# A token mix by seven products: weight sums made by accumulating transfers, one evacuation per stage, and a new order of the token groups

## The edit

The buffer of a stage now goes on through the products: the block of product 0 is loaded, then the blocks for products 0, 1 and 2 are added to it one after the other by transfers that accumulate in the buffer, issued from GpSimd, each after `w_lo` of the stage before it in the chain; product 4 goes on from 3 likewise. GpSimd does no arithmetic on weights or z; VectorE adds z. Products 0 to 2 of the groups are interleaved (groups 0, 1, 2, then 3, 4). TensorE signals once per stage, and VectorE evacuates the three banks with one instruction, product 0 with two (to two blocks of Y), since product 2 no longer goes on in the banks of product 0. Signs of some sums and of the residual change accordingly. The theta stages of later chunks go from 8 + 4r to 7 + 5r. Part of the tail's loads and splits move by a few stages. Changed counts in semaphore waits of the same kind are left out.

```diff
--- before
+++ after
@@ -43,26 +43,43 @@
 
 
 
+
 PRODUCTS = 7
-STEPS = [(q, g) for g in range(TG) for q in (0, 1, 2)] + [
+STEPS = [(q, g) for gs in ((0, 1, 2), (3, 4)) for q in (0, 1, 2) for g in gs] + [
     (3, 0), (3, 1), (4, 0), (4, 1), (3, 2), (3, 3), (4, 2), (4, 3), (3, 4), (5, 0), (4, 4), (6, 0),
     (5, 1), (5, 2), (6, 1), (6, 2), (5, 3), (5, 4), (6, 3), (6, 4)]
 PER = len(STEPS)
 STAGES = [(c, q, g) for c in range(CHUNKS) for q, g in STEPS]
 NS = len(STAGES)
-STARTS = (0, 1, 3, 5)
+STARTS = (0, 1, 2, 3, 5)
 A11, A12, A21, A22 = range(4)
-LOADED = {0: (A11, A21), 1: (A22,), 2: (A12,), 3: (A22,), 4: (A21,), 5: (A11,), 6: (A12,)}
+BASE = {0: A11, 3: A22, 5: A11, 6: A12}
+ADDED = {0: A21, 1: A22, 2: A12, 4: A21}
+GOES_ON = {1: 0, 2: 1, 4: 3}
 RAWS = 5
 WRING = 3
 ZRING = 4
 
-LOADS, FIRST, ADDS = [], [], []
-for s, (_, q, _) in enumerate(STAGES):
-    FIRST.append(len(LOADS))
-    ADDS.append((ADDS[-1] if ADDS else 0) + (KC if q in (0, 1, 2, 4) else 0))
-    for second, blk in enumerate(LOADED[q]):
-        LOADS.append((s, blk, second))
+
+
+LOADS, SLOT, USE, SUMS, AFTER, EVACS, LAST_READ = [], [], [], [], [], [], []
+_of, _sums, _stage = {}, [0] * RAWS, {}
+for s, (c, q, g) in enumerate(STAGES):
+    if q in BASE:
+        LAST_READ.append(s)
+        LOADS.append(s)
+        _of[c, q, g] = len(LOADS) - 1
+    else:
+        _of[c, q, g] = _of[c, GOES_ON[q], g]
+    _stage[c, q, g] = s
+    LAST_READ[_of[c, q, g]] = s
+    USE.append(_of[c, q, g])
+    SLOT.append(USE[s] % RAWS)
+    if q in ADDED:
+        _sums[SLOT[s]] += 1
+    SUMS.append(_sums[SLOT[s]])
+    AFTER.append(_stage[c, GOES_ON[q], g] if q in GOES_ON else None)
+    EVACS.append((EVACS[-1] if EVACS else 0) + (2 if q == 0 else 1))
 
 LAST_USE = {}
 for s, (c, q, _) in enumerate(STAGES):
...
@@ -88,7 +105,7 @@
 def theta_stage(n, r):
     if n in (2, 3):
         return 11 * (n - 2) + 4 + 3 * r
-    return conv_stage(n, 0) + 8 + 4 * r
+    return conv_stage(n, 0) + 7 + 5 * r
 
 
 def angle_stage(n, r):
...
@@ -145,7 +162,8 @@
         def sem(name):
             return top.enter_context(nc.semaphore(name))
 
-        bank = [top.enter_context(nc.psum_tensor(f"bank{b}", [P, 512], F32)) for b in range(8)]
+        psum = top.enter_context(nc.psum_tensor("bank", [P, 8, 512], F32))
+        bank = [psum[:, b] for b in range(8)]
 
         Y = sb(top, "Y", [P, TILES, SEQ])
         ident = sb(top, "ident", [P, P])
...
@@ -289,22 +307,12 @@
                     sp.wait_ge(conv_tap, CONV * (n - 1 if n == 2 else n))
                 sp.dma_start(dst[:], xin[n // 2, group_pair(n)]).then_inc(x_loaded[k], 16)
 
-            def load_w(s):
-                c, q, g = STAGES[s]
-                for n in range(FIRST[s], FIRST[s] + len(LOADED[q])):
-                    if n >= RAWS:
-                        user, _, second = LOADS[n - RAWS]
-                        uq = STAGES[user][1]
-                        if second:
-                            sp.wait_ge(w_added, ADDS[user])
-                        else:
-                            sp.wait_ge(wl_ready, user + 1)
-                            if uq in (0, 1):
-                                sp.wait_ge(w_added, ADDS[user + 1])
-                            if uq == 3:
-                                sp.wait_ge(w_added, ADDS[user + 2])
-                    sp.dma_start(w_raw[:, n % RAWS].rearrange("p k n -> p (k n)"),
-                                 w_tok[c, g, LOADS[n][1]]).then_inc(w_loaded[n % RAWS], 16)
+            def load_w(n):
+                c, q, g = STAGES[LOADS[n]]
+                if n >= RAWS:
+                    sp.wait_ge(wl_ready, LAST_READ[n - RAWS] + 1)
+                sp.dma_start(w_raw[:, n % RAWS].rearrange("p k n -> p (k n)"),
+                             w_tok[c, g, BASE[q]]).then_inc(w_loaded[n % RAWS], 16)
 
             def store_z(n, r):
                 sp.wait_ge(product, 2 * (KC * n + r + 1))
...
@@ -390,56 +400,23 @@
 
         @block.gpsimd
         def _(pool):
-            def add_w(s):
-                q = STAGES[s][1]
-                if q not in (0, 1, 2, 4):
-                    return
-                own = FIRST[s] % RAWS
-                pool.wait_ge(w_loaded[own], 16 * (FIRST[s] // RAWS + 1))
+            def sum_w(s):
+                c, q, g = STAGES[s]
+                slot = SLOT[s]
                 if q == 0:
-                    other = (FIRST[s] + 1) % RAWS
-                    pool.wait_ge(w_loaded[other], 16 * ((FIRST[s] + 1) // RAWS + 1))
-                elif q == 4:
-                    other = FIRST[s - 2] % RAWS
-                    pool.wait_ge(w_loaded[other], 16 * (FIRST[s - 2] // RAWS + 1))
+                    pool.wait_ge(w_loaded[slot], 16 * (USE[s] // RAWS + 1))
                 else:
-                    other = FIRST[s - 1] % RAWS
-                    pool.wait_ge(w_added, ADDS[s - 1])
-                for k in range(KC):
-                    mine, its = w_raw[:, own, k], w_raw[:, other, k]
-                    if q == 0 or q == 1:
-                        nc.gpsimd.tensor_tensor(mine, mine, its, ALU.subtract).then_inc(w_added, 1)
-                    elif q == 2:
-                        nc.gpsimd.tensor_tensor(mine, its, mine, ALU.subtract).then_inc(w_added, 1)
-                    else:
-                        nc.gpsimd.tensor_tensor(mine, mine, its, ALU.add).then_inc(w_added, 1)
-
-            def add_z(c, q):
-                if q in (0, 4):
-                    pool.wait_ge(z_loaded[0], 16 * (3 * c + (1 if q == 0 else 2)))
-                else:
-                    pool.wait_ge(zl_ready, PRODUCTS * c + (1 if q == 1 else 2))
-                pool.wait_ge(z_loaded[1], 16 * (5 * c + {0: 1, 1: 2, 3: 4, 4: 5}[q]))
-                op = ALU.add if q == 1 else ALU.subtract
-                for k in range(KC):
-                    nc.gpsimd.tensor_tensor(z_raw[:, 0, k], z_raw[:, 0, k], z_raw[:, 1, k], op).then_inc(z_added, 1)
+                    pool.wait_ge(wl_ready, AFTER[s] + 1)
+                nc.gpsimd.dma_start(w_raw[:, slot].rearrange("p k n -> p (k n)"), w_tok[c, g, ADDED[q]],
+                                    accum_op=ALU.add).then_inc(w_summed[slot], 16)
 
             pool.wait_ge(soft, 7 + TP)
             for j in range(TILES):
                 for a in range(0, SEQ, SEQ // 4):
                     nc.gpsimd.memset(Y[:, j, a:a + SEQ // 4], 0.0).then_inc(zeroed, 1)
-            for s in range(2):
-                add_w(s)
-            add_z(0, 0)
-            add_w(2)
-            add_z(0, 1)
             for s in range(NS):
-                if s + 3 < NS:
-                    add_w(s + 3)
-                for c in range(CHUNKS):
-                    for q in Z_ADD:
-                        if PER * c + Z_ADD[q] == s:
-                            add_z(c, q)
+                if STAGES[s][1] in ADDED:
+                    sum_w(s)
 
             pool.wait_ge(acc_free, done)
             for n, zero in enumerate((w1_l[64:P, 2], w1_l[0:64, 3], w2_y[:, 0, :, 64:P], w2_y[:, 1, :, 0:64])):
...
@@ -452,14 +429,13 @@
         def _(act):
             def w_hi(s):
                 q = STAGES[s][1]
-                own = FIRST[s] % RAWS
-                if q in (0, 1, 2, 4):
-                    act.wait_ge(w_added, ADDS[s])
+                if q in ADDED:
+                    act.wait_ge(w_summed[SLOT[s]], 16 * SUMS[s])
                 else:
-                    act.wait_ge(w_loaded[own], 16 * (FIRST[s] // RAWS + 1))
+                    act.wait_ge(w_loaded[SLOT[s]], 16 * (USE[s] // RAWS + 1))
                 if s >= WRING:
-                    act.wait_ge(acc_ready, TP * (s - WRING + 1))
-                nc.scalar.activation(w_h[:, s % WRING], w_raw[:, own], ACT.Copy).then_inc(wh_ready, 1)
+                    act.wait_ge(acc_ready, s - WRING + 1)
+                nc.scalar.activation(w_h[:, s % WRING], w_raw[:, SLOT[s]], ACT.Copy).then_inc(wh_ready, 1)
 
             def turn(m, b=6):
                 act.wait_ge(theta_ready, m + 1)
...
@@ -732,30 +710,49 @@
 
             def w_lo(s):
                 dve.wait_ge(wh_ready, s + 1)
-                vec.tensor_tensor(w_l[:, s % WRING], w_raw[:, FIRST[s] % RAWS], w_h[:, s % WRING].bitcast(F32),
+                vec.tensor_tensor(w_l[:, s % WRING], w_raw[:, SLOT[s]], w_h[:, s % WRING].bitcast(F32),
                                   ALU.subtract).then_inc(wl_ready, 1)
+
+            def add_z(c, q):
+                if q in (0, 4):
+                    dve.wait_ge(z_loaded[0], 16 * (3 * c + (1 if q == 0 else 2)))
+                else:
+                    dve.wait_ge(zl_ready, PRODUCTS * c + (1 if q == 1 else 2))
+                dve.wait_ge(z_loaded[1], 16 * (5 * c + {0: 1, 1: 2, 3: 4, 4: 5}[q]))
+                vec.tensor_tensor(z_raw[:, 0], z_raw[:, 0], z_raw[:, 1],
+                                  ALU.add if q == 1 else ALU.subtract).then_inc(z_added, 1)
 
             def evacuate(s):
                 _, q, g = STAGES[s]
                 n = width(g)
```

(88 more changed lines are left out.)

## The program it belongs to

```python
w = softmax(weight)                              # 8 heads x 7 taps
x = causal_conv(x, w)
theta = x @ w_theta
zr, zi = x * cos(theta), x * sin(theta)
u = x + einsum('ts,bsd->btd', w_tok_r, zr) + einsum('ts,bsd->btd', w_tok_i, zi)
x = u + maximum(u @ w_ch, 0.0)
u = x + (x.T @ U @ V).T
out = u + maximum(u @ w_ch1, 0.0) @ w_ch2
```

## Baseline

| | before |
|---|---|
| time, median of 3 (lowest to highest) | 3000.33 us (2996.26 to 3001.62) |
| profiled execution: its time, its span | 2998.16 us, 2996.4 us |
| busy over the span: TensorE, VectorE, ScalarE, GpSimd | 2784.1, 2411.9, 1007.4, 1180.8 us |
| 1000 to 2000 us: TensorE, VectorE, ScalarE, GpSimd | 942.78, 870.47, 324.95, 489.57 us |
| granted clock: 100-200, 200-400, 400-1000, 1000-2000, 2000-2350 us | 0.90, 0.97, 0.99, 0.98, 1.00 |
| transfer engines' busy share, 1000 to 2000 us | 0.47 |

### Profiler output for the unedited kernel

How to read it: one execution, slowest core, us unless ns; L and a number is a source line. 1 busy time by engine, 2 the same in 40 slices (tenths; PEclk the granted TensorE clock), 3 DMA queues, 4 the chain that set the end, 5 groups by cost and what they waited for, 6 DMA issues and landing times.

```text
span 2996.4 us, 38901 instructions
## 1 busy us (share of the span) xinstructions
PE 2784.1 (93%) x14491; PEld 2668.8 (89%) x14491; DVE 2411.9 (80%) x3169; ACT 1007.4 (34%) x1349; POOL 1180.8 (39%) x824
## 2 busy tenths in 40 slices
PE   2689999899999999998999999998999999999999
PEld 2679889899899898898998998988999998999999
DVE  7878889889988988898889889889777885656665
ACT  3233333233333333332333332333322243334343
POOL 5732743735626527437356265365283000000000
PEclk7899999999999999999999999999999999999999
DMA  3434544545455345345454444453454100000000
GB/s 138 158 130 154 182 140 173 182 162 182 142 188 186 133 173 182 140 173 180 163 174 149 165 157 171 169 175 135 170 194 147 50 1 11 36 28 26 35 28 32
DMA packets 102797, 397.99 MB, mean 133 GB/s; under 512 B 10704, under 2 KB 28784, under 8 KB 102512
## 3 DMA queue, kind: packets, MB, share of 16 engines
q1 hardware_dynamic: 102640, 395.89, 37.6%
HBM read 356.92 MB, written 38.93 MB: 132 GB/s over the span
## 4 chain that ended last, share of the span: by engine, by line
PE 49%; DVE 37%; issue 9%; ACT 4%; DMA 1%; DVEq 0%; POOL 0%; ACTq 0%; SPq 0%; POOLq 0%
DVE attn L679 10%; DVE w_l L735 9%; PE bank L1008 9%; PE bank L1009 9%; PE bank L1007 9%; DVE Y L750 8%; ACT w_h L462 2%; DVE z_op L730 2%; PE bank L1100 2%; PE bank L977 2%; PE bank L1103 2%; PE bank L1104 2%; PE bank L1102 2%; DVE attn L676 2%; PE bank L1101 2%
## 5 line engine op out<-in xcount | busy, mean ns | idle before, releaser
L1007 PE MATMUL bank<-w_h,z_op 128*128 128x424 f32 (+1 forms) x3465 | 1245.2, 359 | 70.0 <-DVE Y L750 45.4
L1008 PE MATMUL bank<-w_l,z_op 128*128 128x424 f32 (+1 forms) x3465 | 1238.4, 357 | 0.0
L1009 PE MATMUL bank<-w_h,z_op 128*128 128x424 f32 (+1 forms) x3465 | 1236.1, 357 | 0.0
L462 ACT ACTIVATE w_h<-w_raw 128x1272 fp32r<-128x1272 f32 x385 | 486.5, 1265 | 1129.3 <-PE bank L1009 1092.9
L735 DVE TENSOR_TENSOR w_l<-w_raw,w_h 128x1272 fp32r<-128x1272 f32 x385 | 645.6, 1677 | 146.1 <-ACT w_h L462 145.9
L1007 PEld LDWEIGHTS bank<-w_h,z_op 128*128 128x128 f32 x3465 | 658.9, 190 | 98.2 <-issue 54.9
L1008 PEld LDWEIGHTS bank<-w_l,z_op 128*128 128x128 f32 x3465 | 658.1, 190 | 17.5
L750 DVE TENSOR_TENSOR Y<-bank,Y 128x424 f32<-128x424 f32 (+1 forms) x990 | 532.1, 586 | 175.3 <-PE bank L1009 174.6
L1009 PEld LDWEIGHTS bank<-w_h,z_op 128*128 128x128 f32 x3465 | 657.4, 190 | 16.5
L411 POOL TENSOR_TENSOR w_raw<-w_raw 128x424 f32<-128x424 f32 x330 | 484.3, 1495 | 285.6 <-DMA w_raw<-in_w_tok 279.4
L415 POOL TENSOR_TENSOR w_raw<-w_raw 128x424 f32<-128x424 f32 x165 | 255.5, 1581 | 378.9 <-DMA w_raw<-in_w_tok 378.9
(11 more groups left out here) (111 smaller groups left out, 2918.2 us busy)
## 6 DMA issues: line engine op xcount, KB each, us to landing
w_raw<-in_w_tok SPq DMA_DIRECT2D x440, 636.0 KB, 4.8
z_raw<-z_out SPq DMA_DIRECT2D x88, 576.0 KB, 4.0
z_out<-zf SPq DMA_DIRECT2D x66, 384.0 KB, 3.1
x_win<-in_xin SPq DMA_DIRECT2D x22, 585.0 KB, 6.0
out<-res SPq DMA_DIRECT2D x22, 576.0 KB, 2.8
v_raw<-in_v SPq DMA_DIRECT2D x11, 144.0 KB, 2.6
w_raw<-in_w SPq DMA_DIRECT2D x1, 1536.0 KB, 6.6
w_raw<-in_w SPq DMA_DIRECT2D x1, 576.0 KB, 7.9
```

Source lines behind the costliest of these rows:

```text
L462: nc.scalar.activation(w_h[:, s % WRING], w_raw[:, own], ACT.Copy).then_inc(wh_ready, 1)
L1007: mm(o, zh, wh, start=(k == 0 and not goes_on), stop=False, skip_group_check=goes_on)
L1008: mm(o, zh, wl, start=False, stop=False, skip_group_check=goes_on)
L1009: last = mm(o, zl, wh, start=False, stop=(k == KC - 1), skip_group_check=goes_on)
```

## Timing with the edit

Faster: a run takes 4.6% less time than it did.

| | before | after |
|---|---|---|
| time, median (lowest to highest) | 3000.97 us (2996.26 to 3007.60) | 2862.52 us (2859.61 to 2866.35) |
| ratio, 95% interval | | 0.9538, 0.9515 to 0.9561 |
| profiled execution: its time, its span | 2998.16 us, 2996.4 us | 2859.61 us, 2857.8 us |
| the mix, first to last stage matmul | 65.5 to 2367.7 us | 66.3 to 2231.9 us |

The change makes the kernel faster by 138 us, 4.6%. Nearly all of it lies in the token mix, which is 2302 us long before and 2165 us after. The two lines that follow are the view by windows, over the mix alone, first of the kernel before; the columns are length, busy us of TensorE, its weight loads, VectorE, ScalarE and GpSimd (with instructions), then granted clock, transfer engines' share and GB/s.

A forecast was written before the change was run, and what follows sets the result against it. The prediction took TensorE to set the pace in the token mix, held up by waits for VectorE: 3000 - 95 (waits) - 20 (clock) + 20 (new waits) = 2905 us, range 2835 to 3010.

The forecast's parts named there:

- TensorE sets the pace, and its idle time and clock are what can be won: Token mix, 1000 to 2000 us: TensorE busy 943 of 1000 us; to be won, 107.6 us of waits, about 40 of clock.
- VectorE gets 80 + 130 us back: Split and convolution step on VectorE: with GpSimd's 1180 us of arithmetic gone, some 80 + 130 us expected back.
- The z sums: The 44 z sums were to add about 60 us to VectorE.
- What VectorE saves by the merged evacuation: Three evacuations (1.76 us) become one (1.45 us): 385 x 0.3 = 116 us saved, against 80 us for evacuating the first sum twice.
- the clock: Granted clock 0.97 to 0.99 in the mix: about 40 us of full-speed time, of which 20 us were taken as gain.
- The two large waits: TensorE's waits for VectorE, theta for the product before 67.2 us and an evacuation 40.4 us; 95 of 108 us taken.
- The 20 us given back for new waits: Allowance of 20 us added to the forecast time for new waits.
- The spacing of theta removes its 67 us wait: Theta stages move from four to five apart, so their 67.2 us wait for the product before should nearly vanish.
- The accumulating transfers cost about twice as much, and there is room: Half of 440 transfers accumulate; at twice the cost engines reach about 63% busy, landing some 10 us, room roughly 12 us.
- The path to a slower kernel: Accumulating transfers exceed their room: one microsecond late on 220 stages means about 3125 us; slower given 0.15.

## Afterwards

### Why the prediction was right, and where its reasons were not

**The main cause.** The kernel got faster because GpSimd stopped reading SBUF beside VectorE. VectorE's operations whose tensors both lie in SBUF had been lengthened: the split of the weight block took 1677 ns instead of 1478, the convolution step 933 instead of 612. VectorE held 37% of the chain that ended last, the work and waits that lead back from the last instruction (22% after), TensorE waited for it, and the granted clock of the mix was 0.98 where it is 0.99 with the gaps closed. With GpSimd's adds cut to 8 columns, and nothing else changed, the kernel before took 2817 us in place of 2995. With 729 us of dead GpSimd adds (on a spare buffer in SBUF, used by nobody) put into the changed kernel it took 2992 us, as long as the kernel before (2995). With 898 us of dead GpSimd memsets, which read nothing, it took 2861 us, as without them. The Trainium skill, in SBUF — State Buffer, section "Who interferes with whom", states this rule: a VectorE instruction with two SBUF inputs contends with a GpSimd instruction that reads SBUF, and not with one that only writes. The three runs agree with it, and so does the same operation on 128 x 384 in the trace before: 738 ns with two SBUF tensors, 543 with one of them in a bank.

**TensorE sets the pace, and its idle time and clock are what can be won: right.** Its time outside matmuls in the mix fell from 146 to 51 us, 95 us, where the forecast had 95 us of waits less 20 us of new ones, 75 net. Its matmuls took 42 us less at a higher granted clock (0.99 for 0.98), where 20 us of an estimated 40 had been taken.

**VectorE gets 80 + 130 us back: right.** The split came down by 77 us and the convolution by 129 us. The z sums cost 44 x 1.35 = 60 us as forecast. The single evacuation was estimated at 1.45 us and took 1.47.

**What VectorE saves by the merged evacuation: too high, and made good by luck.** The prediction took the three old evacuations of a stage as 3 x 586 ns, 1.76 us. Their records overlap: all 1155 of them made 532.1 + 87.9 = 620.0 us of busy time, 1.61 us a stage, so merging saves 0.14 us a stage and not 0.3. One evacuation per stage in the kernel before, and nothing else changed, took 58 us off VectorE, not 116. With the 81 us of the second evacuation of the first product, evacuations take 27 us more in the changed kernel (647 us), where 36 us less had been forecast. What the sum left out makes up for it: other operations on SBUF were stretched too, and the split of z (139.0 to 104.1 us), the clamp of the angle (53.3 to 24.3), the first tap of the convolution (52.6 to 27.9) and a few more brought some 108 us back.

**Where the 43 us between 2905 and 2862 come from.** The mis-sized term is the clock: 42 us for 20. The two large waits (theta for the product, and an evacuation) fell from 107.6 to 3.1 us, 104.5 for the 95 taken. The 20 us given back for new waits were about right: theta's wait for the convolution grew by 18.2 us, from 11.8 to 30.0. Another 9 us of TensorE's idle time closed outside these waits, mostly before 150 us. Together that is 42 us.

**The spacing of theta removes its 67 us wait: wrong as a gain.** The wait does go when only the spacing is changed in the kernel before (to 6.5 us), but the first theta, one stage earlier, then waits 95.8 us for the convolution, and the kernel is 33 us slower. With the old spacing put back into the changed kernel it took 2848 us, no more than with the new. Without GpSimd's arithmetic the wait vanishes at the old spacing too (1.8 us). It was VectorE's lateness, not the distance of the stages. The prediction had these 67 us right for the wrong reason, and that part of its agreement is luck.

**The merged evacuation: a real but small part of the time.** Alone in the kernel before it brought 27 us. Cutting it in three in the changed kernel cost 33 us.

**The accumulating transfers cost about twice as much, and there is room: right.** In the trace they take 28.1% of the transfer engines for 143.3 MB, plain ones 25.1% for 252.6 MB, so 1.97 times as much per byte. The busy share of the transfer engines from 1000 to 2000 us went from 0.47 to 0.69, where 0.63 was forecast. The median accumulating transfer lands in 6.2 us, well below the 10 us allowed and the 12 us of room; the slowest took 16.7 us. The path to a slower kernel did not open: ScalarE's rounding waited for such transfers 17 times, 74.5 us in all, but TensorE's list of waits names none, and holding GpSimd for 4.1 us behind each of them with memsets changed nothing.

**What stays open.** The kernel before with its adds cut short was 45 us faster than the changed kernel (37 by the ratios to the kernel before). It leaves most of the weight and z sums out, has none of them on VectorE, and evacuates the first product once, where the change puts 60 and 81 us on VectorE. Which of these, or the new order, or the busier transfer engines, makes up the difference was not tried. Nor was the new order of the groups tried by itself.

### What to carry to other kernels

Before taking GpSimd for free, compare the mean of a VectorE operation with two SBUF tensors to its shortest time, and to a like operation that reads a bank: if only the first is stretched, GpSimd's reads are in its way, and moving them to accumulating transfers paid here even at twice the transfer cost, with the transfer engines 69% busy at the end. When a wait names an engine that is late, moving the waiting stage can just move the wait, as it did here; make the late engine's work shorter. And when short operations follow one another, take busy time divided by count for what each costs, not the mean of their durations: the records overlap, 537 ns for 586 here.

### What the runs showed of the hardware

Dead GpSimd work of 898 us cost nothing as memsets and 729 us cost 129 us as adds, a sharper difference than expected. With the adds three convolution steps took 3.77 us instead of 1.67, about as long as the 3.30 us of adds beside them. A second group behaves otherwise: the clamp of the angle (a tensor-scalar operation on 128 x 384, SBUF to SBUF) took 814 ns before, 360 after, and 429 beside the memsets, so for it writes matter too. The Trainium skill, in SBUF — State Buffer, section "Who interferes with whom", has tensor-scalar operations among those that can enter a mode that uses both ports and contends with GpSimd, which fits. Half the weight transfers accumulating raised the transfer engines' share in the mix from 0.46 to 0.67. The plain ones cost those engines as much per byte as before (37.6% of the span for 395.9 MB, 25.1% for 252.6 MB), and plain weight loads landed in 3.9 us for 4.8, but the transfers of z landed later (loads 6.5 us for 4.0, stores 5.4 for 3.1). Why the transfers of z land later was not tried.
